# The attention's output store: on ScalarE's queue, one transfer for both batches, and a load in four parts

### Which function is being tuned?

```python
state = gamma * state + einsum('bhd,bhe->bhde', k[:, :, t], v[:, :, t])   # for t in range(768)
y[:, :, t] = scale * einsum('bhd,bhde->bhe', q[:, :, t], state)           # 4 batches, 8 heads, 64 wide
...
x = y.transpose(0, 2, 1, 3).reshape(3072, 512)
h = (x @ w1) * (x @ w2) @ w3                                              # 512 -> 1024 -> 1024
x = h @ w_out                                                             # -> 512
h = maximum(maximum(x @ v1, x @ v2), x @ v3)                              # 512 -> 768
out = h @ v_out                                                           # -> 512
```

### What does the change do?

The scratch tensor is laid out by chunk, so that two feature blocks of a chunk are contiguous (1 KB). `store_y` is gone from SyncE. ScalarE, behind each copy into `x_out`, waits for the copy's semaphore and issues one transfer of 256 KB for both batches. `load_x` becomes four transfers, one for each feature block, in pieces of 512 B. Counts of semaphores follow.

```diff
@@ -178,7 +178,7 @@
             return ctx.enter_context(nc.semaphore(name))
 
         wf_dram = nc.dram_tensor("wf_scratch", (P, K1, D), F32, kind="Internal").ap()
-        x_dram = nc.dram_tensor("x_scratch", (2, P, KD, SEQ), F32, kind="Internal").ap()
+        x_dram = nc.dram_tensor("x_scratch", (2, P, CHUNKS, KD, P), F32, kind="Internal").ap()
         h_dram = nc.dram_tensor("h_scratch", (BATCH, P, PRODUCTS, K1 // 2, HALF), F32, kind="Internal").ap()
         x2_dram = nc.dram_tensor("x2_scratch", (P, KD, 2, BATCH * HALF), F32, kind="Internal").ap()
         m_dram = nc.dram_tensor("m_scratch", (9, P, 2, PRODUCTS, 2, P), F32, kind="Internal").ap()
@@ -500,15 +500,6 @@
             def load_kt(turn):
                 i = CHUNKS * (turn // 5) + turn % 5
                 sp.dma_start(kt_sb[turn % 2][:, :, :], qkv[i, 3]).then_inc(kt_loaded[turn % 2], 16)
-
-            def store_y(i):
-                cb = i % CHUNKS
-                for odd in range(2):
-                    n = 2 * (i - CHUNKS) + odd
-                    sp.wait_ge(x_evicted, 2 * i + odd + 1)
-                    for b in range(2):
-                        sp.dma_start(x_dram[b, :, 2 * odd:2 * odd + 2, cb * P:(cb + 1) * P],
-                                     x_out[n % 5][:, b]).then_inc(x_stored[n % 5], 16)
 
             load_fold(0)
             load_fold(1)
@@ -558,8 +549,6 @@
                     load_v(i + 2)
                     if cb < CHUNKS - 1 and turn + 2 < 10:
                         load_kt(turn + 2)
-                if i >= CHUNKS:
-                    store_y(i)
                 if i == ROUNDS - 2:
                     sp.wait_ge(wf_copied, K1)
                     sp.dma_start(wf_dram[:, 0:7], wf_stage[:, :, :]).then_inc(wf_stored, 16)
@@ -637,8 +626,10 @@
             def load_x(b):
                 sp.wait_ge(up1.items_ready, PRODUCTS * b)
                 for i in range(5):
-                    sp.wait_ge(x_stored[i], 32 * X_STORES[i])
-                sp.dma_start(x01[:, 1], x_dram[b - 2]).then_inc(x_loaded, 16)
+                    sp.wait_ge(x_stored[i], 16 * X_STORES[i])
+                for k in range(KD):
+                    sp.dma_start(x01[:, 1, k, :].rearrange("p (c i) -> p c i", c=CHUNKS), x_dram[b - 2, :, :, k])\
+                        .then_inc(x_loaded, 16)
 
 
             sp.wait_ge(up1.items_ready, PRODUCTS)
@@ -1248,8 +1239,12 @@
                     else:
                         n = 2 * (i - CHUNKS) + odd
                         if n >= 5:
-                            act.wait_ge(x_stored[n % 5], 32 * (n // 5))
+                            act.wait_ge(x_stored[n % 5], 16 * (n // 5))
                         copy(x_out[n % 5][:, :, :, :], y).then_inc(x_evicted, 1)
+                        act.wait_ge(x_evicted, 2 * i + odd + 1)
+                        act.dma_start(x_dram[:, :, cb, 2 * odd:2 * odd + 2].rearrange("b p k c -> p b (k c)"),
+                                      x_out[n % 5][:, :, :, :].rearrange("p b k c -> p b (k c)"))\
+                            .then_inc(x_stored[n % 5], 16)
 
             def split_item(u, b, n):
                 if slot_free(u, b, n):
@@ -1275,7 +1270,7 @@
                 if u is up1 and q == 2:
 
                     for i in range(2):
-                        act.wait_ge(x_stored[i], 32 * X_STORES[i])
+                        act.wait_ge(x_stored[i], 16 * X_STORES[i])
                 if u is up2 and q == 3:
 
                     act.wait_ge(down1.stored[0], 32 * 4)
@@ -1571,7 +1566,7 @@
                     elif b < 2:
                         dve.wait_ge(x_evicted, 2 * CHUNKS)
                     else:
-                        dve.wait_ge(x_loaded, 16 * (b - 1))
+                        dve.wait_ge(x_loaded, 16 * KD * (b - 1))
                     op = nc.vector.tensor_tensor(as_runs(u.t3[b], u), raw[1, 1], raw[0, 1], ALU.subtract)
                 elif k == 1:
                     dve.wait_ge(u.t_made, 4 * b + 1)
```

### What does the profiler show before the change?

The page is one execution under the profiler, slowest core; times in us unless marked ns, Lnnn a source line. Parts: engine busy times, 40 slices in busy tenths (PEclk is TensorE's granted clock), DMA queues, the critical chain, the costliest instruction groups (busy, mean ns, idle before and its releaser), DMA issues.

```text
span 822.5 us, 14163 instructions
## 1 busy us (share of the span) xinstructions
PE 813.1 (99%) x5517; PEld 753.7 (92%) x5517; DVE 599.8 (73%) x970; ACT 278.9 (34%) x529; POOL 201.0 (24%) x174
## 2 busy tenths in 40 slices
PE   8999999999999999999999999999999999999998
PEld 7889989999999999999999988778888888899998
DVE  5869776885675677798878867987575866787664
ACT  5556561230130222435564522232002201333541
POOL 0035531133241322314220413232022134211000
PEclk9999999999999999999999999999999999999999
DMA  8859993225124236378799269899966577559772
GB/s 340 338 178 354 369 333 121 91 94 186 68 96 182 97 113 240 127 277 317 276 315 323 102 251 352 340 389 390 375 268 254 230 309 269 177 178 353 233 251 103
DMA packets 82963, 198.59 MB, mean 241 GB/s; under 512 B 5200, under 2 KB 48080, under 8 KB 78928
## 3 DMA queue, kind: packets, MB, share of 16 engines
q1 hardware_dynamic: 82896, 197.68, 65.4%
HBM read 124.79 MB, written 72.88 MB: 240 GB/s over the span
## 4 chain that ended last, share of the span: by engine, by line
PE 94%; DMA 2%; DVE 1%; SPq 1%; issue 0%; ACT 0%; DVEq 0%
PE bank L883 30%; PE bank L884 29%; PE bank L885 29%; PE bank L928 2%; PE bank L980 2%; DMA kt_sb<-qkv 1%; DVE m_slot L1483 1%; PE bank L1014 1%; PE bank L944 1%; DMA fold_raw<-fold 1%; DMA k_sb<-qkv 1%; SPq L510 0%; SPq L492 0%; ACT kt_sb L1238 0%; PE bank L963 0%
## 5 line engine op out<-in xcount | busy, mean ns | idle before, releaser
L801 POOL TENSOR_TENSOR h_set<-h_set 128x384 f32<-128x384 f32 (+1 forms) x91 | 109.2, 1200 | 350.1 <-DMA h_scratch<-h_set 163.1
L883 PE MATMUL bank<-xs_hi,w_hi 128*128 128x384 f32 x448 | 150.0, 335 | 0.0
L885 PE MATMUL bank<-xs_hi,w_lo 128*128 128x384 f32 x448 | 149.7, 334 | 0.0
L884 PE MATMUL bank<-xs_lo,w_hi 128*128 128x384 f32 x448 | 149.7, 334 | 0.0
L883 PE MATMUL bank<-xs_hi,m_slot 128*128 128x512 f32 x378 | 147.3, 390 | 1.5 <-DVE v_temp L1598 1.1
L884 PE MATMUL bank<-xs_lo,m_slot 128*128 128x512 f32 x378 | 147.1, 389 | 0.0
L885 PE MATMUL bank<-xs_hi,m_slot 128*128 128x512 f32 x378 | 147.1, 389 | 0.0
L1598 DVE TENSOR_TENSOR temp<-temp,bank 128x384 f32<-128x384 f32 (+1 forms) x134 | 80.5, 604 | 53.9 <-PE bank L885 53.6
L1598 DVE TENSOR_TENSOR h_set<-h_set,bank 128x384 f32<-128x384 f32 (+1 forms) x125 | 74.9, 600 | 59.8 <-PE bank L885 53.8
L1191 ACT ACTIVATE h_set<-bank 128x384 f32<-128x384 f32 (+1 forms) x50 | 26.5, 531 | 231.9 <-PE bank L885 231.9
L883 PEld LDWEIGHTS bank<-xs_hi,m_slot 128*128 128x128 f32 x378 | 71.0, 188 | 17.0 <-DVE v_temp L1598 1.6
(11 more groups left out here) (112 smaller groups left out, 1360.9 us busy)
## 6 DMA issues: line engine op xcount, KB each, us to landing
h_raw<-h_scratch SPq DMA_DIRECT2D x98, 384.0 KB, 5.5
m_slot<-m_scratch SPq DMA_DIRECT2D x18, 1792.0 KB, 10.2
h_scratch<-h_set SPq DMA_DIRECT2D x25, 768.0 KB, 3.8
m_scratch<-m_slot SPq DMA_DIRECT2D x9, 1792.0 KB, 13.3
h_scratch<-h_set SPq DMA_DIRECT2D x16, 576.0 KB, 2.9
h_scratch<-h_set SPq DMA_DIRECT2D x9, 1024.0 KB, 4.9
k_sb<-qkv SPq DMA_DIRECT2D x12, 512.0 KB, 6.2
q_sb<-qkv SPq DMA_DIRECT2D x12, 512.0 KB, 6.8
```

What stands on the lines that cost most here:

```text
L801: return nc.gpsimd.tensor_tensor(dst, a, b, ALU.subtract)
L883: nc.tensor.matmul(dst, w_hi, v_hi, start=first, stop=False, skip_group_check=True)
L884: nc.tensor.matmul(dst, w_hi, v_lo, start=False, stop=False, skip_group_check=True)
L885: return nc.tensor.matmul(dst, w_lo, v_hi, start=False, stop=last, skip_group_check=True)
```

### How fast was the old version?

| what | before |
|---|---|
| median of 3 runs | 824.12 us (823.8 to 824.96) |
| the profiled execution's own time | 824.38 us |
| its span in the profile | 822.5 us |
| TensorE matmul busy | 813.1 us, 99% |
| VectorE busy | 599.8 us, 73% |
| ScalarE busy | 278.9 us, 34% |
| GpSimd busy | 201.0 us, 24% |
| stores of `x_out` | 24 of 128 KB, 5.5 us from issue to landing |
| loads of `x01[:, 1]` | 2 of 1536 KB, 8.4 us from issue to landing |

### What was expected?

The prediction took TensorE to bound the kernel nearly everywhere. From 824.1 us it took off 1.5 us for an earlier key load and added 1.8 us for ScalarE's stores: about 824.4 us, range 823.0 to 826.8 us.

### What happened to the run time?

Change in run time: +0.18%.

Over 22 runs of each kernel the changed kernel takes 825.66 us in the median (823.9 to 827.97), the kernel before 824.09 us (821.93 to 827.39). The ratio is 1.0018, 95% interval 1.001 to 1.0025: about 1.5 us slower. The profiled execution of the changed kernel took 825.62 us; its span in the profile is 823.4 us, against 822.5 us. So this one pair of traces differs by 0.9 us, less than the medians do.

What follows compares the result with a forecast made beforehand.

Steps and rivals of the forecast that it cites:

- The step on ScalarE's cost: At the end of the attention ScalarE's waits and store issues delay TensorE by 0.7 to 2.4 us, 1.8 in the sum.
- The step on the gain: Between 100 and 120 us an earlier transposed-key load gives TensorE back 1.3 to 1.8 us, 1.5 in the sum.
- The load in four parts: Loads back in 512 B pieces take longer, but the old one lands about 6 us ahead of its reader: nothing added.
- The strongest way to be slower: At the end of the attention ScalarE's issues block at full DMA engines some 1.5 us each, four times: about 827.5 us.

### Why was the prediction right, and where it was off?

The forecast was 824.4 us, in a range of 823.0 to 826.8 us, most likely within 0.2% of before. The time came out at 825.66 us, 1.5 us (0.18%, interval 0.10% to 0.25%) above before. The range held it, and the most likely outcome was met closely. That is in part luck: of the two terms of the sum, a gain of 1.5 us and a cost of 1.8 us, the gain didn't come and the cost was somewhat smaller, and the range was wide enough for the loss of one term. The point was 1.3 us low.

**Main cause, stated outright.** At the end of the attention ScalarE waits for its own copy and issues a store between pieces of work for which TensorE waits: the copies of the output, the splits (high parts of operands of the first network) and a snapshot of a partial product. With only the last four of the twelve stores put back on SyncE the kernel took 824.11 us, for 825.58 us of the changed kernel on the same chip, 1.47 us less. TensorE's stretch from the last state product to the second snapshot of the first network took 10.90 us before, 12.26 and 11.98 us in two traces of the changed kernel, and 10.91 us with the four stores back. In the first trace all of the 1.36 us is at ScalarE's door: TensorE waits for the second copy, and then for the first snapshot and the fifth split. In the second trace, of 1.08 us, about 0.6 us is a late value load, which landed 0.5 us behind the copy that the profile names. Putting the four stores back also moved 2 MB of other stores on SyncE's queue from 108 to 116 us, out of the stretch in which TensorE waits for late transfers. So that the four stores carry the cost is shown; how it divides between ScalarE's order and this traffic is open.

With each store cut to 16 of 128 partitions the key load came in time and TensorE didn't wait for the copies, ScalarE issuing between them all the same. With the four stores still issued by ScalarE but behind the work that TensorE waits for, the waits for the copies, the splits and the snapshot were not to be seen either. But in both runs TensorE lost 0.5 us in the product with the last state, most likely waiting for instructions, which can hide a part of what ScalarE's order would cost. The second of these took 825.11 us, which is too near to both kernels to tell them apart.

**The step on ScalarE's cost was right in its mechanism, and in its size in one of two traces.** I expected 0.2 to 0.9 us of waiting for the copies and 0.5 to 1.5 us more at the next split (I called the fifth the fourth) and the snapshot, 0.7 to 2.4 us together and 1.8 us in the sum. The traces show 1.36 and 1.08 us, in two parts: up to the first network's first matmul 0.55 and 0.75 us, of which 0.6 us in the second trace is the value load's; behind it 0.81 and 0.33 us. ScalarE's own share of the second trace, about 0.5 us, is below what I expected. A store with its wait cost less than my 0.8 us: the next split came 1.16 us later for two of them at the first pair of copies and 1.33 us at the second, about 0.6 us each. In steady rounds ScalarE idled for 2.3 to 4.4 us ahead of each late key load and hid it, as expected.

**The step on the gain failed.** I said that the 1.8 us of idle time end at a transposed-key load, that taking SyncE's 2.71 us of store issues away would bring it in 1 to 3 us earlier, and that 1.5 us would come back. Two things were wrong.

First, only 0.47 us of the 1.8 us ended at the key load. The other 1.33 us ended at two query loads. Those did land 1.5 and 1.9 us earlier after the change, and their waits went. But TensorE met the next late transfers instead: 1.46 us in the first trace and 1.64 us in the second, each ending 1.3 to 1.5 us behind a late packet of the queue of instructions, and then the keys again, for 0.32 us, or the values, for 0.6 us. TensorE's idle time from 100 to 130 us went from 1.80 to 2.37 us in the first trace.

Second, an earlier issue was not an earlier landing. In the first trace the last key load was issued 2.71 us earlier (equal by chance to the 2.71 us of store issues, which stood ahead of it by 4 us and more) and landed 0.48 us earlier, after 10.62 us for 8.39 us. In the second it was issued 1.2 us earlier and landed no earlier. Counted from ScalarE's first copy of the second half of the attention, its decay started at 24.64 and 24.61 us, for 23.94 us before. From 100 to 110 us the DMA engines are busy to a share of 1.02 before and 1.05 after, at 354 and 402 GB/s: a load that is issued earlier waits longer there. This is the DMA view of the changed kernel from 108 to 112 us (packets, MB, share of 16 engines for each queue):

```profile
q1 hardware_dynamic: 240, 0.92, 65.7%
q10 hardware_dynamic: 577, 0.56, 40.1%
```

q10 is ScalarE's queue. It carries only stores, whose data are read back from 188 us on, while the last key load is still under way in q1. The Trainium skill, "DMA: Bandwidth & Descriptors", section "Issuing engines are not separate DMA queues", states that transfers from ScalarE, SyncE and GpSimd run on the same 16 DMA engines and interleave, and that using several issuers saves only sequencer time. The trace agrees: 65.7% and 40.1% share the same engines in those 4 us, and the earlier issue of 2.71 us bought a landing earlier by 0.48 us.

That the loads wait behind the traffic was tested. With each store cut to 16 of 128 partitions, issued by ScalarE all the same, the last key load landed after 5.96 us, the waits for the last key loads were gone, and the kernel took 823.07 us, 2.5 us under the changed one. With all twelve stores on SyncE the last key decay came 2.6 us earlier relative to the attention's second half than in the changed kernel, but TensorE stood still for 1.7 us in three rounds instead, each time until 1.3 to 1.5 us behind an instruction packet, and the time was 824.56 us, between the two. Whether the second queue by itself costs anything in time is therefore open.

**The load in four parts adds nothing**, as expected. It holds SyncE for 3.95 and 5.19 us, for 0.33 us of the single transfer, and the first load back has landed by 197.7 us, but its reader on VectorE starts only at 203.44 us, and from the second snapshot to the end both kernels take 696.7 us.

**The strongest way to be slower didn't occur.** ScalarE's issues did not block at the full DMA engines for 1.5 us: eleven of twelve took 0.37 to 0.40 us, one 0.57 us, and in a second trace of the kernel none took over 0.62 us. The 827.5 us that I gave for this case don't follow from its terms either: four issues of 1.5 us are 6 us.

### What carries over to other kernels?

Where the DMA engines are full, the issue time ahead of a load is no gain to be had: count the bytes that share the engines with it, and ask which of them are needed last. Look up for each wait of the bottleneck engine which transfer ends it; here three quarters of the idle time belonged to another load than the one argued from, and when it was gone the next late transfer took its place. A releaser that the profile names may have been done long before: compare its end with the start of what waited. A store that moves to a compute engine's order has a price only where another engine waits for that engine's next result, so read the slack at the end of the stage, not in its steady rounds; here four stores of twelve carried it. And an edit that takes issues out of a queue moves up everything behind them, wanted or not.

### What did the runs show of the hardware?

In these traces SyncE's issues take longer when much is queued, and ScalarE's less so. In the kernel before, the four stores of 128 KB that SyncE issues from 109.04 us on, at the full DMA engines, took 0.66 to 1.33 us each, and the next four, from 115.27 us on, 0.36 to 0.49 us. In the changed kernel ScalarE's stores of 256 KB, twice the bytes in as many pieces, took 0.37 us in the median on a queue that holds little else; the longest in any of the kernels took 0.97 us. The load in 512 B pieces cost SyncE about 1 us a transfer (3.95 us for four, 768 pieces each), where one with large pieces took 0.33 us.

TensorE stood still at fixed places of its program, 126 matmuls apart, when a 16 KB packet of the queue of kind "instruction" had ended less than about 1.5 us before. With all twelve stores on SyncE it did so three times, for 0.34, 0.75 and 0.61 us; with the stores small, and with the last four late, it did so within the product with the last state, which took 2.09 us for 1.59 us. The packets came late with the DMA engines full. That the one causes the other is read from the times and was not tested.
